# Attention kernel: the preparation of q and k in six units instead of eight, weighted values in five pieces instead of three

### What does this kernel compute?

```python
# attention over B=2, H=8, S=768, D=64; 6 hash bits
q_bits = (einsum('bhsd,dk->bhsk', q, proj) > 0); k_bits = the same of k
mask   = bucket(q_bits)[..., :, None] == bucket(k_bits)[..., None, :]
scores = where(mask, q @ k.T / 8, -1e9)
attn   = softmax(scores)                 # row max, exp, sum + 1e-9
x      = (attn @ v) as rows of 512       # 1536 rows
x      = mixture of 8 experts, top 2 (512 -> 1024 relu -> 512)
out    = gated feed-forward (512 -> 2048 -> 512)
```

### What does the change do?

A later pair's q and k are prepared in six units, at steps 0, 1, 2 (q) and 3, 4, 5 (k) of a pair: two transpose, and ScalarE copies them to a fp32 tile, `turned`. The third makes the hash bits of both heads from `turned` with two fp32 matmuls into column halves of TensorE's array. VectorE thresholds them in one instruction into `hash_s`, from where SyncE's queue moves them to the stacks, eight moves a pair. GpSimd splits `turned` into high and low parts. A head's weighted values are done in steps 1 to 5 of the next head, one chunk each and two in the last. The first pair is prepared as before.

```diff
+    UNIT_STEPS = {0: 0, 1: 1, 2: 2, 4: 3, 5: 4, 6: 5}
+    FIRST_STEPS = {1: 0, 2: 1, 3: 2, 4: 3, 5: 4, 6: 5}
-    CHUNKS = NT // 2
+    PIECES = ((0,), (1,), (2,), (3,), (4, 5))
...
 def unit_at(n):
-    return n // PS + 1, n % PS - (n < PS)
+    return n // PS + 1, (FIRST_STEPS if n < PS else UNIT_STEPS).get(n % PS, -1)
...
 # SyncE
+def move_hashes(pr):
+    if pr == 1:
+        sp.wait_ge(s_wide, 4)
+    for side, which, s in ((0, QB, s_hq), (1, KB, s_hk)):
+        sp.wait_ge(s_ud, drained(pr, side + 1))
+        for hh in range(2):
+            for half in range(2):
+                at = half * D + hh * 32
+                sp.dma_start(stack(2 * (pr % 2) + hh, which)[D:D + 2 * bits, half * HALF:(half + 1) * HALF].bitcast(F32),
+                             hash_s[at:at + 2 * bits, side]).then_inc(s, 16)
...
-                    sp.wait_ge(s_ud, UNITS * pr + u)
+                    if pr:
+                        sp.wait_ge(s_qklo, 4 * (pr - 1) + u)
+                    else:
+                        sp.wait_ge(s_ud, u)
...
                 elif pr + 1 < PAIRS:
                     load_qk(pr + 1)
                 if pr:
                     load_v(pr)
+                    move_hashes(pr)
                 if pr < 6:
                     stage_chunk(0, pr)
...
 # GpSimd; before it, once: zeros in the hash rows of stacks 2 and 3, hash_w, thr_w
-            for c in range(4):
-                split_chunk(0, c)
+            def round_half(pr, i):
+                c = slice(i % 2 * HALF, (i % 2 + 1) * HALF)
+                hi, lo = ((q_hi, q_lo), (k_hi, k_lo))[i // 2]
+                n = 4 * (pr - 1) + i + 1
+                pool.wait_ge(s_hi, 4 * pr + i + 1)
+                if i in (0, 2):
+                    pool.wait_ge((s_stq, s_stk)[i // 2], moved(pr))
+                nc.gpsimd.tensor_tensor(hi[:, c], turned[:, c], ones_col[:].to_broadcast([P, HALF]), ALU.mult).then_inc(s_qkhi, 1)
+                pool.wait_ge(s_qkhi, n)
+                nc.gpsimd.tensor_tensor(lo[:, c], turned[:, c], hi[:, c].bitcast(F32), ALU.subtract).then_inc(s_qklo, 1)
+            for pr in range(1, PAIRS):
+                for i in range(4):
+                    round_half(pr, i)
+                if pr <= 4:
+                    split_chunk(0, pr - 1)
...
 # TensorE, later pairs
+            def unit(pr, u):
+                side, part = divmod(u, 3)
+                if part == 0:
+                    pe.wait_ge((s_q, s_k)[side], 32 * (pr + 1))
+                    pe.wait_ge(s_ud, drained(pr, side))
+                else:
+                    pe.wait_ge(s_hi, 4 * pr + 2 * side + part)
+                if part < 2:
+                    raw = (q_raw, k_raw)[side]
+                    for j in range(NT // 2):
+                        last = nc.tensor.transpose(psM[:, j * P:(j + 1) * P],
+                                                   raw[:, part * (NT // 2) + j].rearrange("p h d -> p (h d)"), ident[:])
+                else:
+                    if pr == 1:
+                        pe.wait_ge(s_wide, 20)
+                    for half in range(2):
+                        last = nc.tensor.matmul(psM[half * D:(half + 1) * D, 0:HALF], hash_w[:, side],
+                                                turned[:, half * HALF:(half + 1) * HALF], start=True, stop=True)
+                last.then_inc(s_unit, 1)
...
 # TensorE, scores, at a pair's first
-                    pe.wait_ge(s_ud, UNITS * (n // PS + 1))
+                    pe.wait_ge(s_ud, drained(n // PS + 1, 0))
+                    at_least(pe, s_hq, hashes_moved(n // PS + 1))
+                    at_least(pe, s_hk, hashes_moved(n // PS + 1))
                     pe.wait_ge(s_stq, moved(n // PS + 1))
                     pe.wait_ge(s_stk, moved(n // PS + 1))
...
-                for c in (2 * part, 2 * part + 1):
+                for c in PIECES[part]:
...
-                if t % 2 and hd:
-                    weighted(hd - 1, t // 2)
+                if t and hd:
+                    weighted(hd - 1, t - 1)
...
 # VectorE, later pairs
+            def unit(pr, side):
+                dve.wait_ge(s_unit, units_done(pr, 3 * side + 3))
+                at_least(dve, (s_hq, s_hk)[side], hashes_moved(pr))
+                nc.vector.tensor_scalar(hash_s[:, side], psM[:, 0:HALF], thr_w[:, side:side + 1], thr_w[:, 2 + side:3 + side],
+                                        ALU.is_gt, ALU.mult).then_inc(s_ud, 1)
...
 # ScalarE, later pairs
+            def unit(pr, u):
+                side, half = divmod(u, 3)
+                act.wait_ge(s_unit, units_done(pr, u + 1))
+                at_least(act, s_qklo, 4 * (pr - 1) + 2 * (side - 1) + half + 1)
+                nc.scalar.activation(turned[:, half * HALF:(half + 1) * HALF], psM[:, 0:HALF], ACT.Copy,
+                                     scale=1.0 if side else SCALE).then_inc(s_hi, 1)
```

More of the change, by code:

```diff
@@ L28, in attention_moe_ffn @@
     UNITS = 8
+    LATER_UNITS = 6
+    UNIT_STEPS = {0: 0, 1: 1, 2: 2, 4: 3, 5: 4, 6: 5}
+    FIRST_STEPS = {1: 0, 2: 1, 3: 2, 4: 3, 5: 4, 6: 5}
     PS = 2 * NT
-    CHUNKS = NT // 2
+    PIECES = ((0,), (1,), (2,), (3,), (4, 5))
     HALF = S // 2
@@ L127, in attention_moe_ffn @@
             thrQ, thrK, sclQ, sclK = (thr[:, i:i + 1] for i in range(4))
+            turned = tmp(c, "turned", [P, S])
+            hash_w = tmp(c, "hash_w", [P, 2, D])
+            hash_s = tmp(c, "hash_s", [P, 2, HALF])
+            thr_w = tmp(c, "thr_w", [P, 4])
             neg_max = tmp(c, "neg_max", [P, 2, 2])
@@ L230, in av_bank, with unit_bank, units_done, drained @@
             return psM if hd == HEADS - 1 else psV
-        def unit_bank(u, first):
-            return (psS[:, 0, 0], psS[:, 0, 1], psS[:, 1, 0], psS[:, 1, 1], psT[:, 0], psT[:, 1], psV, psM)[u] if first else psM
+        def unit_bank(u):
+            return (psS[:, 0, 0], psS[:, 0, 1], psS[:, 1, 0], psS[:, 1, 1], psT[:, 0], psT[:, 1], psV, psM)[u]
+        def units_done(pr, u):
+            return (UNITS + LATER_UNITS * (pr - 1) if pr else 0) + u
+        def drained(pr, u):
+            return (UNITS + 2 * (pr - 1) if pr else 0) + u
         def moved(pr):
             return max(96 * pr - 48, 0)
+        def hashes_moved(pr):
+            return max(64 * (pr - 1), 0)
         def columns(t, buf, j):
@@ L264, in attention_moe_ffn @@
         s_stq = sem("s_stq"); s_stk = sem("s_stk")
+        s_hq = sem("s_hq"); s_hk = sem("s_hk")
+        s_wide = sem("s_wide")
+        s_qkhi = sem("s_qkhi"); s_qklo = sem("s_qklo")
         s_ud = sem("s_ud")
@@ L391, in unit_at @@
         def unit_at(n):
-            return n // PS + 1, n % PS - (n < PS)
+            return n // PS + 1, (FIRST_STEPS if n < PS else UNIT_STEPS).get(n % PS, -1)
         def attention_over(eng):
-            eng.wait_ge(s_unit, UNITS * PAIRS)
+            eng.wait_ge(s_unit, units_done(PAIRS, 0))
             eng.wait_ge(s_hi, 4 * PAIRS)
-            eng.wait_ge(s_ud, UNITS * PAIRS)
+            eng.wait_ge(s_ud, drained(PAIRS, 0))
+            eng.wait_ge(s_qklo, 4 * (PAIRS - 1))
             eng.wait_ge(s_T, STEPS)
@@ L406, in attention_over @@
             eng.wait_ge(s_stk, moved(PAIRS))
+            eng.wait_ge(s_hq, hashes_moved(PAIRS))
+            eng.wait_ge(s_hk, hashes_moved(PAIRS))
             eng.wait_ge(s_first, 6)
@@ L414, in load_qk @@
                 src = 2 * pr
-                for raw, view, s, u in ((q_raw, q_v, s_q, 2), (k_raw, k_v, s_k, 4)):
-                    if pr:
-                        sp.wait_ge(s_unit, UNITS * (pr - 1) + u)
+                for raw, view, s, u in ((q_raw, q_v, s_q, 2), (k_raw, k_v, s_k, 4 if pr == 1 else 5)):
+                    sp.wait_ge(s_unit, units_done(pr - 1, u))
                     for hh in range(2):
@@ L422, in load_v @@
                 if pr >= 2:
-                    sp.wait_ge(s_AV, 2 * CHUNKS * (pr - 1))
+                    sp.wait_ge(s_AV, 2 * len(PIECES) * (pr - 1))
                 sp.dma_start(v_raw[:, pr % 2], v_v[2 * pr:2 * pr + 2].rearrange("h p n -> p h n")).then_inc(s_v[pr % 2], 16)
+            def move_hashes(pr):
[8 more added lines that the diff above has]
+                                         hash_s[at:at + 2 * bits, side]).then_inc(s, 16)
             def stage_chunk(block, c):
@@ L546, in _ @@
             pool.wait_ge(s_first, 6)
-            for c in range(4):
-                split_chunk(0, c)
+            for slot in (2, 3):
+                for which in (QB, KB):
+                    nc.gpsimd.memset(stack(slot, which)[D:P].bitcast(F32), 0.0).then_inc(s_wide, 1)
+            pool.wait_ge(s_wide, 4)
+            nc.gpsimd.memset(hash_w[:], 0.0).then_inc(s_wide, 1)
+            nc.gpsimd.memset(thr_w[:, 0:2], 0.0).then_inc(s_wide, 1)
+            nc.gpsimd.memset(thr_w[:, 2:3], -MASK).then_inc(s_wide, 1)
@@ new lines, in _ @@
+            nc.gpsimd.memset(thr_w[:, 3:4], 1.0).then_inc(s_wide, 1)
+            pool.wait_ge(s_proj, 32)
+            pool.wait_ge(s_sign, 4)
+            for n in range(4):
```

(80 more changed lines are left out.)

### What did one profiled run look like?

The page is one execution under the profiler, slowest core; times in us unless marked ns, Lnnn a source line. Parts: engine busy times, 40 slices in busy tenths (PEclk is TensorE's granted clock), DMA queues, the critical chain, the costliest instruction groups (busy, mean ns, idle before and its releaser), DMA issues.

```text
span 932.9 us, 13476 instructions
## 1 busy us (share of the span) xinstructions
PE 891.1 (96%) x4984; PEld 776.9 (83%) x4984; DVE 394.2 (42%) x751; ACT 414.6 (44%) x698; POOL 307.7 (33%) x208
## 2 busy tenths in 40 slices
PE   7999999999998799999999999997999999999997
PEld 6667666667656799999999999997989899998996
DVE  6877776776855622222222222222233333333222
ACT  5767667666665034334343443422443322333222
POOL 3201100000600145685555746589653200100100
PEclk9999999999999799999999999999999999999999
DMA  6772473364303123856646544453432110000000
GB/s 161 176 173 67 111 176 90 86 153 105 116 13 113 37 83 125 261 162 213 201 173 225 168 139 152 149 172 117 139 128 69 40 40 22 34 0 0 35 1 34
DMA packets 69269, 103.97 MB, mean 111 GB/s; under 512 B 33269, under 2 KB 35317, under 8 KB 69205
## 3 DMA queue, kind: packets, MB, share of 16 engines
q1 hardware_dynamic: 54112, 72.75, 26.7%
q0 software_dynamic: 5488, 15.51, 5.2%
q10 hardware_dynamic: 9604, 14.88, 4.8%
HBM read 64.61 MB, written 20.81 MB: 92 GB/s over the span
## 4 chain that ended last, share of the span: by engine, by line
PE 85%; DVE 8%; issue 3%; ACT 3%; POOL 1%; DMA 0%; ACTq 0%; POOLq 0%; DVEq 0%
PE psS L889 15%; PE psS L1028 15%; PE psS L1043 10%; PE psS L907 7%; PE psV L764 7%; PE psS L737 5%; PE psV L1043 5%; PE psT L750 5%; PE psV L907 4%; PE psM L907 4%; DVE W L1102 3%; PE psM L721 2%; PE psT L922 1%; DVE neg_max L1108 1%; ACT probT L1432 1%
## 5 line engine op out<-in xcount | busy, mean ns | idle before, releaser
L539 POOL TENSOR_TENSOR W<-staged,W 128x1024 fp32r<-128x1024 f32 x80 | 191.4, 2395 | 130.8 <-ACT W L1499 112.4
L889 PE MATMUL psS<-xT_hi,W 128*128 128x416 f32 x512 | 142.3, 359 | 1.1 <-DVE xT_lo L1305 1.1
L1028 PE MATMUL psS<-x2T_hi,W 128*128 (+1 forms) x512 | 134.2, 344 | 1.6 <-ACT x2T_hi L1567 1.6
L1423 ACT ACTIVATE prob<-psS,exp_arg 128x768 f32<-128x768 f32 x96 | 95.5, 994 | 27.7 <-DVE exp_arg L1111 27.5
L1108 DVE TENSOR_REDUCE neg_max<-psS 128x1 f32<-128x768 f32 x96 | 91.5, 953 | 36.1 <-PE psS L737 35.3
L1311 DVE SCALAR_TENSOR_TENSOR hT_lo<-psS,hT_hi 128x416 fp32r<-128x416 f32 x64 | 37.9, 592 | 156.8 <-ACT hT_hi L1492 156.8
L1432 ACT ACTIVATE probT<-psT 128x768 f32<-128x768 f32 x96 | 78.0, 812 | 55.4 <-PE psT L750 53.8
L1028 PEld LDWEIGHTS psS<-x2T_hi,W 128*128 128x128 f32 x512 | 94.5, 191 | 7.0 <-ACT x2T_hi L1567 2.0
L737 PE MATMUL psS<-W 128*128 128x384 f32 x384 | 91.2, 360 | 4.4 <-ACT prob L1423 3.6
L534 POOL TENSOR_TENSOR W<-staged,ones_col 128x1024 fp32r<-128x1024 f32 x13 | 24.6, 1895 | 214.4 <-PE psS L737 132.8
L1379 DVE TENSOR_TENSOR g_sb<-psS,sig 128x384 f32<-128x384 f32 x64 | 35.7, 558 | 140.5 <-ACT sig L1573 140.5
(11 more groups left out here) (262 smaller groups left out, 1405.5 us busy)
## 6 DMA issues: line engine op xcount, KB each, us to landing
staged<-in_moe_w SPq DMA_DIRECT2D x64, 512.0 KB, 3.6
ys_dram<-x_sb ACTq DMA_DIRECT2D x68, 208.0 KB
W<-q_hi SPq DMA_DIRECT2D x30, 192.0 KB, 3.6
W<-k_hi SPq DMA_DIRECT2D x30, 192.0 KB, 3.8
staged<-in_moe_w_in SPq DMA_DIRECT2D x8, 512.0 KB, 3.5
staged<-in_moe_w_out SPq DMA_DIRECT2D x8, 512.0 KB, 3.6
v_raw<-in_v SPq DMA_DIRECT2D x8, 384.0 KB, 4.4
x_dram<-x_sb SPq DMA_DIRECT2D x2, 1536.0 KB, 7.0
```

Source lines behind the costliest of these rows:

```text
L539: nc.gpsimd.tensor_tensor(W[:, at + BLOCK:at + BLOCK + CH], staged[:, n % 2], W[:, at:at + CH].bitcast(F32), ALU.subtract).then_inc(s_spli ...
L889: mm = nc.tensor.matmul(psS[:, 0, f % 2, 0:TM], W[:, at:at + P], x[:, t % 2, c], start=c == 0 and n == 0, stop=c == DC - 1 and n == 2)
L1028: mm = nc.tensor.matmul(psS[:, 0, f % 2, 0:GN], W[:, at:at + P], x[:, bass.ds(buf + c * GN, GN)], start=c == 0 and n == 0, stop=c == DC - ...
L1423: nc.scalar.activation(prob[:, o, :].rearrange("p (a c) -> p a c", a=2), psS[:, o, :, 0:HALF], ACT.Exp, bias=exp_arg[:, o, 0:1], scale=exp ...
```

### What were the times without the change?

| | |
|---|---|
| time, median of 3 runs | 935.34 us (934.54 to 935.37) |
| span of the profiled execution | 932.9 us |
| PE / DVE / ACT / POOL busy | 891.1 / 394.2 / 414.6 / 307.7 us |
| stretch 94.90 to 128.70 (one pair, 12 steps) | 33.80 us: PE 31.88, DVE 24.88, ACT 23.21, POOL 4.26 busy |
| POOL TENSOR_TENSOR, 128x1024, copy / subtraction | 1,893 / 2,388 ns |
| DVE low part of q or k, 128x384 | 558 ns |
| DVE threshold into the stack, 64x384 | 678 ns, two a unit |

### What was expected?

TensorE was taken to set the pace (31.88 of a pair's 33.8 us). Waiting for hash moves adds 2.5 us a pair, 13 for five; first pair adds about 6, last gives back 2: 17 us more, 952 us, range 931 to 963.

### What happened to the run time?

The edit cost 5.3% of the run time.

The new kernel takes 983.42 us (median of 4 runs, 982.59 to 985.62) against 935.17 us: 48 us more, a ratio of 1.0526 with a 95% interval of 1.0512 to 1.0540. The profiled execution spans 981.9 us, where the kernel before spanned 932.9.

The account below looks back on a forecast made before the run.

Parts of the forecast that it names:

- The direction and the mechanism: Whole kernel: slower, chance 0.77, because TensorE waits some 5 us a pair for hash moves issued last on SyncE's queue.
- The gain where nothing waits: TensorE in a pair: 1.8 us less matmuls and most waits on VectorE gone, about 3.0 us saved in all.
- The queue, first term: when the k moves begin: SyncE's queue: last k half turned one step later (2.4 us) plus GpSimd's slower split, some 3.5 us later in all.
- The queue, second term: the price of a hash move: SyncE's queue, after the v load: eight hash moves at 0.46 us or more each, to about 142.
- The landing: After the last hash move's issue: 3.2 us to land, at 145, or 31.5 us after the pair's first step.
- the k moves and loads ahead: SyncE's queue before the hash moves: k moves from 124.48, q and k loads issued by 132.97, v 1.27 us more.
- A term that was missing: the clock: TensorE after a wait: the prediction gave no time for a lower clock.
- The ends: First pair: queue ends later still, about 6 us more; last preparation, with no further q and k to load, gives back 2.

### Why was the prediction wrong?

The direction and the mechanism were right, the size was not: 952 us were predicted, with a range up to 963, and 983.4 measured, an excess of 48 us where 17 were forecast. The main cause of the measured outcome is that the eight hash moves stand last in SyncE's queue, so that TensorE waits at the first scores of every later pair: 54.8 us in seven waits. With the same moves issued before the loads of q, k and v, and nothing else changed, the kernel took 925.8 us. Three steps of the prediction failed: it moved the last k half by one step where the code moves it by two, it priced a hash move too low, and it had no term for the lower clock behind a wait.

- **The gain where nothing waits** was put at 3.0 us a pair. It is 2.7: with the moves issued early a pair takes 31.7 us with 0.6 of wait in it, against 33.8. TensorE came to the next pair's scores 25.8 us after the first step, 26 were predicted. The total was right, its parts were not, and that is partly luck. The prediction took 1.8 us of it from matmuls, but TensorE's busy time fell by only 0.8, from 31.88 to 31.1 us (32.97 in the new kernel's pair less 1.85 of low clock): a hash unit takes 0.80 and not 0.72 us, and single pieces of the weighted values cost about 0.6 us a pair that had no term of their own (four single pieces a head, 0.80 us each where half a double one is 0.72). The waits gave 1.9 us, where about 1.2 were counted on.
- **The queue, first term: when the k moves begin.** The prediction said one step later than before (2.4 us), and with the split 3.5 us. The step table was misread: it is two steps. The half was turned 14.2 us into the pair, the kernel before did it at 8.9, and the k moves began at 17.6 instead of 10.9, 6.7 us later. Of these, 5.3 are the two steps and 1.4 the split, for which 1.1 had been predicted. This is the largest mis-sized term of the wait. With the k units one step earlier the kernel took 968.6 us, 2.5 us less for each of six pairs.
- **The queue, second term: the price of a hash move.** The prediction took 0.46 us or a little more, 4.2 us for the eight; 0.46 was the shortest issue that the trace of before had, and others there took 0.6 and more. Measured were 0.78 us, eight of them 6.2 us, 2 us more than assumed. With four of the eight moved into an idle stretch of the queue the kernel took 961.3 us, 3.2 us less a pair. The Trainium skill, in "DMA: Bandwidth & Descriptors", in the section on the anatomy of one DMA, puts dispatch at some 50 ns and calls descriptor generation "small, variable". That section is written for DMAs from GpSimd, so the 0.78 us on SyncE's queue neither bears it out nor contradicts it.
- **The landing** was put at 3.2 us after the last issue and took 1.5; the k moves and loads ahead took 8.5 us together, where the prediction added up 9.8. These errors went the other way, and without them the forecast would have been further off. Together the four are 3.2 + 2.0 - 1.7 - 1.2, or 2.3 us: the wait was 8.0 us where 5.5 follow from the prediction's figures (it said "some 5").
- **A term that was missing: the clock.** Behind the wait looked at above the granted clock was 0.53 over 4.2 us, that is, most of it at 1.2 GHz, and the same work took 1.85 us longer; over the seven waits that is 13.4 us. The prediction has no line for it. That it follows from idling is shown by matmuls put into the wait: with 64 of them attention ran at 1.00 throughout, and with 32 six of seven waits were followed by full speed. The Trainium skill, in "TensorE: Matmul & The Clock Gate", in the section on oscillation, describes a kernel whose waits for DMA make each next block of matmuls start cold. The trace agrees: behind each of the seven waits the first scores took 1.62 us, where at full clock they take 0.96.
- **The ends.** The first pair's wait was 10.1 us, which with the low clock and less the gain makes 9 us where 6 were predicted. The last preparation has no q and k to load; that was to turn the loss into a gain of 2 us, but its wait was still 5.1 us, which with the low clock and less the gain is a loss of some 4 us.

The sum then closes: 54.8 us of waits and 13.4 us of low clock, against 48.2 us measured, leave a gain of 20.0 us, 2.9 us a pair, near the 2.7 read from the kernel without the long waits.

What was not the main cause: the weighted values in five pieces alone took 2.7 us off the kernel before, and with the split on VectorE instead of GpSimd the kernel took 985.5 us, because the split then stood behind other work there and the k moves began no sooner. The new preparation of q and k is itself a gain: with the two fp32 hash units, the old three pieces, and VectorE's thresholds written straight into the stacks, the kernel took 921.1 us.

### What carries over to other kernels?

Count the entries of a DMA queue as work in order, each with the issue time that the trace shows for its like, and put what the busiest engine waits for before loads that are needed a stage later; here that order alone was worth 58 us. When work moves to later steps, read from the code at which step its last part is now done, and carry that time through split, queue and landing to the wait at the end. Price a wait of several microseconds on TensorE at more than its length: here waits of 4 to 10 us were each followed by the low clock, which came on top with 1.7 to 2.0 us in the new kernel.

### What was not expected of the hardware?

- A move of 18 KB between tiles on the chip, 12 rows of 1,536 bytes, holds SyncE's queue for 0.78 us, where single moves of 192 KB in the same pair held it for 0.46 to 0.82. A small transfer is not a cheap issue.
- TensorE's clock can fall after work has begun again. After 2.24 us of idling the first scores and transposes ran at full speed (0.93 and 0.87 us), and the next pieces took 1.55 and 1.65 us. Yet 2.37 us of idling in the first pair of the same run were followed by full speed.
- A plain fp32 matmul of 128x128 with a 128x128 weight took 14.3 / 64 = 0.22 us, while a transpose of the same shape takes 0.11 us (six in 0.66). The trace records two matmuls for each of the 64 and one for each transpose, so filling estimated from transposes was off by a factor of two.
